# Delta attention, mixture and feed-forward: VectorE's stages dealt anew over a batch's four steps, last expert loads unpaced

## The edit

In the first place of a step `back_tok` moves one step later, `norms` moves from the second place of the `UNPACK` step to the first place of the next one, and the solve steps are cut 0-1, 2-7, 8-10, 11-14 instead of 0-3, 4-6, 7-10, 11-14, with `back_turned` going to the second place of `BACK`. The last product of `norms` becomes `scale_lower`. On SyncE five paced pieces of two experts' second layer (576, 576, 384, 576 and 576 KB) become one load of 1,536 KB and one of 1,152 KB, both unpaced.

```diff
--- before.py
+++ after.py
@@ -363,12 +363,10 @@
                 first_layer_sent.extend(sent)
         sp.wait_ge(join_full, NTILE)
         sp.wait_ge(early_ready, NTILE)
-        for f in (slice(0, 3), slice(3, 6), slice(6, 8)):
-            paced(part_of_second, 0, f)
+        all_sent.extend(sent)
+        load_expert(sp, w2_sb[0], w2, 0, w2_loaded[0])
         sp.wait_ge(u_full, NTILE)
-        for f in (slice(2, 5), slice(5, 8)):
-            paced(part_of_second, 1, f)
-        all_sent.extend(sent)
+        load_piece(sp, w2_sb[1], w2, 1, slice(2, 8), w2_loaded[0])
 
     def on_gpsimd(pool):
         nc.gpsimd.memset(k_raw[:, :, :, D:], 0.0).then_inc(pads_ready, 1)
@@ -863,6 +861,8 @@
             then(8)
             dve.wait_ge(inv_clear, m + 1)
             nc.vector.tensor_copy(diagonal(inv), small[:, 8, :]).then_inc(solve, 1)
+
+        def scale_lower(m):
             own = small[:, 8, :].rearrange("p (r i) -> p r i", r=2).unsqueeze(3).to_broadcast([P, 2, HALF, HALF])
             nc.vector.tensor_tensor(scaled[:], lower_halves, own, ALU.mult).then_inc(solve, 1)
 
@@ -938,14 +938,16 @@
                                         mixed[:, 0:DM], ALU.subtract).then_inc(resid_ready, 1)
             early_reads(g)
             early_part(g)
+            if (m := batch_at(g, BACK - 1)) is not None:
+                back_tok(m)
             if (m := batch_at(g, UNPACK)) is not None:
                 unpack(m)
             if (m := batch_at(g, SOLVE_A)) is not None:
-                solve_steps(m, 0, 4)
+                norms(m)
             if (m := batch_at(g, SOLVE_B)) is not None:
-                solve_steps(m, 7, 11)
+                solve_steps(m, 2, 8)
             if (m := batch_at(g, BACK)) is not None:
-                back_turned(m)
+                solve_steps(m, 11, HALF - 1)
             if 0 <= g < NTILE - 1:
                 dve.wait_ge(dS_full, g + 1)
                 dve.wait_ge(state_ready, 4 * g + 4)
@@ -954,14 +956,14 @@
                     own = state[par * SECOND:(par + 1) * SECOND, two:two + 2, :, par * D:(par + 1) * D]
                     gain = deep[par * SECOND:(par + 1) * SECOND, two:two + 2, 0:DM].rearrange("p b (h r d) -> p b h r d", r=2, d=D)
                     nc.vector.tensor_tensor(own, own, gain[:, :, :, par, :], ALU.add).then_inc(state_ready, 1)
-            if (m := batch_at(g, UNPACK)) is not None:
-                norms(m)
             if (m := batch_at(g, SOLVE_A)) is not None:
-                solve_steps(m, 4, 7)
+                scale_lower(m)
+                solve_steps(m, 0, 2)
             if (m := batch_at(g, SOLVE_B)) is not None:
-                solve_steps(m, 11, HALF - 1)
+                solve_steps(m, 8, 11)
             if (m := batch_at(g, BACK)) is not None:
-                back_tok(m)
+                back_turned(m)
+
 
     banks = [deep[:, b] for b in range(B)] + [mixed, kept, *turned]
     handed = dict(banks=banks, y_full=y_full, turn_full=turn_full, logits_kept=logits_kept,
@@ -1362,7 +1364,7 @@
             turned_c(n)
         for i in range(2):
             pe.wait_ge(handed["piece_loaded"][i], 16 * handed["all_sent"][i])
-        pe.wait_ge(w2_loaded[0], 2 * 16)
+        pe.wait_ge(w2_loaded[0], 4 * 16)
         pe.wait_ge(hT_read, 2)
         experts_out(0, 0, KE // 2)
         turned_hidden(1)
```

## The program it belongs to

```python
# attention, per (batch, head); q, k, v are (4, 8, 768, 48)
k_n = k / (norm(k) + 1e-6)
for t in range(S):
    y[t] = q[t] @ state
    v_old = state.T @ k_n[t]
    state = state + beta[t] * outer(k_n[t], v[t] - v_old)
# soft mixture, x = y as (3072, 384); 8 experts of 4 slots, F = 1024
logits = x @ phi
d = exp(logits - logits.max(0)); d /= d.sum(0) + 1e-9
slot_in = d.T @ x                       # 32 slots
slot_out[e] = relu(slot_in[e] @ w1[e]) @ w2[e]
c = exp(logits - logits.max(1)); c /= c.sum(1) + 1e-9
x = c @ slot_out
# feed forward, d_ff = 2048
h = x @ w_in
out = maximum(0.01 * h, h) @ w_out
```

## Where the time went without the edit

| What | Value |
|---|---|
| measured, median of 3 runs | 573.14 us (lowest 563.84, highest 1585.0) |
| profiled execution, own time | 570.97 us |
| profiled execution, span | 569.2 us |
| PE, DVE, ACT, POOL busy | 510.7, 339.6, 273.8, 143.7 us |
| mean granted TensorE clock | 0.924 of 2.4 GHz |
| granted clock 100-120, 120-140, 140-160 us | 1.00, 0.83, 0.97 |
| granted clock 160-180, 180-200, 200-220, 220-240 us | 0.77, 0.74, 0.74, 0.74 |
| DMA rate 260-270, 270-280, 280-290 us | 209, 211, 234 GB/s |
| DMA rate 290-300, 300-310, 310-320 us | 377, 372, 379 GB/s |
| PE idle at L1343 (second expert product) until a DMA of expert weights landed | 11.2 us, once |
| VectorE, 16-row solve steps n = 8 to 10, and n = 11 to 14 | 1.9 us, 2.1 us |
| VectorE, L888 `inv_t`, L893 `inv_tok`, L867 `scaled` | 1.96, 1.12, 0.69 us |

### Its profile

The page is one execution under the profiler, slowest core; times in us unless marked ns, Lnnn a source line. Parts: engine busy times, 40 slices in busy tenths (PEclk is TensorE's granted clock), DMA queues, the critical chain, the costliest instruction groups (busy, mean ns, idle before and its releaser), DMA issues.

```text
span 569.2 us, 19792 instructions
## 1 busy us (share of the span) xinstructions
PE 510.7 (90%) x8282; PEld 441.7 (78%) x8282; DVE 339.6 (60%) x676; ACT 273.8 (48%) x614; POOL 143.7 (25%) x202
## 2 busy tenths in 40 slices
PE   7878988989978977888994796999999999999997
PEld 4566777778877867777641266999999999999997
DVE  3897779577757577443562148565565565655653
ACT  5874756557735523343320054454454544544542
POOL 9953354443524424451000316000000000000000
PEclk9997999979969768776998798999999999999999
DMA  9943244553322134556799920010010010100101
GB/s 145 166 72 62 51 81 76 99 131 66 66 45 64 22 90 125 163 168 235 224 319 372 381 77 2 1 56 0 0 55 0 0 55 0 55 0 0 55 1 55
DMA packets 91242, 51.74 MB, mean 91 GB/s; under 512 B 72576, under 2 KB 86048, under 8 KB 91168
## 3 DMA queue, kind: packets, MB, share of 16 engines
q1 hardware_dynamic: 87296, 48.47, 32.7%
q0 software_dynamic: 1152, 1.59, 1.6%
q10 hardware_dynamic: 2720, 0.59, 0.8%
HBM read 45.91 MB, written 4.72 MB: 89 GB/s over the span
## 4 chain that ended last, share of the span: by engine, by line
PE 74%; DVE 13%; DMA 4%; issue 4%; ACT 2%; POOL 2%; SPq 1%; DVEq 0%; ACTq 0%; POOLq 0%
PE turned L1489 6%; PE turned L1491 6%; PE turned L1490 6%; PE deep L533 5%; PE deep L1474 4%; PE turned L559 3%; DMA w<-in_moe_w_dram 3%; PE mixed L1489 3%; PE mixed L1490 3%; PE kept L1489 3%; PE kept L1491 3%; PE kept L1490 3%; PE mixed L1491 3%; PE mixed L451 3%; PE turned L486 3%
## 5 line engine op out<-in xcount | busy, mean ns | idle before, releaser
L1532 DVE TENSOR_TENSOR g_full<-leaked,deep 128x512 f32<-128x512 f32 x96 | 66.0, 688 | 91.2 <-ACT leaked L1507 90.7
L1507 ACT ACTIVATE leaked<-deep 128x512 f32<-128x512 f32 x96 | 57.4, 599 | 105.8 <-PE deep L1474 105.8
L956 DVE TENSOR_TENSOR state<-state,deep 64x384 f32<-64x384 f32 x92 | 50.8, 552 | 48.2 <-PE deep L533 45.9
L1537 DVE TENSOR_TENSOR g_lo<-g_full,g_hi 128x512 fp32r<-128x512 f32 x96 | 70.9, 738 | 0.2
L1490 PE MATMUL turned<-w_lo,g_hi 128*128 128x384 f32 x192 | 64.3, 335 | 0.0
L1489 PE MATMUL turned<-w_hi,g_hi 128*128 128x384 f32 x192 | 64.3, 335 | 0.0
L1491 PE MATMUL turned<-w_hi,g_lo 128*128 128x384 f32 x192 | 64.3, 335 | 0.0
L1512 ACT CAST g_hi<-g_full 128x512 fp32r<-128x512 f32 x96 | 58.8, 612 | 3.6 <-DVE g_full L1532 3.6
L500 PE MATMUL mixed<-resid,whole_t 64*64 64x48 f32 x736 | 30.0, 235 | 16.7 <-DVE resid L936 15.3
L500 PEld LDWEIGHTS mixed<-resid,whole_t 64*64 64x64 f32 x736 | 27.1, 150 | 21.6 <-issue 21.4
L1474 PE MATMUL deep<-c_stack,m_stack 128*128 (+1 forms) x96 | 37.9, 399 | 0.0
(11 more groups left out here) (208 smaller groups left out, 1208.5 us busy)
## 6 DMA issues: line engine op xcount, KB each, us to landing
w<-in_moe_w_dram SPq DMA_DIRECT2D x24, 512.0 KB, 4.4
w<-in_moe_w_dram SPq DMA_DIRECT2D x5, 1536.0 KB, 16.4
v_raw<-in_v_dram SPq DMA_DIRECT2D x96, 48.0 KB, 2.1
out_dram<-out_sb SPq DMA_DIRECT2D x24, 192.0 KB, 1.9
k_raw<-in_k_dram SPq DMA_DIRECT2D x88, 48.0 KB, 3.1
w<-in_moe_w_dram SPq DMA_DIRECT2D x6, 576.0 KB, 4.9
w_in_sb<-in_moe_w_in_dram SPq DMA_DIRECT2D x4, 768.0 KB, 12.8
w_out_sb<-in_moe_w_out_dram SPq DMA_DIRECT2D x4, 768.0 KB, 12.5
```

The lines of the kernel that those rows point to most:

```text
L956: nc.vector.tensor_tensor(own, own, gain[:, :, :, par, :], ALU.add).then_inc(state_ready, 1)
L1507: nc.scalar.mul(leaked[k % 2][:], h_ps[k % SLOTS][:], LEAK).then_inc(scaled_done, 1)
L1532: nc.vector.tensor_tensor(g_full[k % 2][:], leaked[k % 2][:], h_ps[k % SLOTS][:], ALU.max).then_inc(max_done, 1)
L1537: nc.vector.tensor_tensor(g_lo[slot][:], g_full[(k - 1) % 2][:], g_hi[slot][:].bitcast(F32), ALU.subtract).then_inc(lo_done, 1)
```

## Measured

Run time went down by 2.2%.

| What | Before | After |
|---|---|---|
| median of 10 runs each | 571.91 us | 554.10 us |
| ratio after to before, 95% interval | | 0.9775, 0.9728 to 0.9821 |
| ratio of the two medians | | 0.969 |
| profiled execution, own time / span | 570.97 / 569.2 us | 558.49 / 556.7 us |
| first / last residual (L936) starts | 50.30 / 268.91 us | 52.17 / 256.60 us |

The account below looks back on a forecast made before the run. The prediction took TensorE to bound most attention-loop steps and VectorE one in four, with the second expert product waiting for weights. From 571.5 us it took 8 (loop) and 5 (loads): 558.5 us, range 551 to 568.

Parts of the forecast that it names:

- Norms in the wrong place: Attention loop, one step of four: VectorE runs norms between state add and next residual, losing some 3 us, four times.
- New work ahead of residuals: Second places of loop steps: moved work costs some 0.5 us five times and 0.2 in the others, 3 to 4 us.
- Those six solve steps: Emptied second place behind the residual: six solve steps were said to fit, as norms do in a 4.7 us window.
- A third taken off: Attention loop: net 12 us cut to 8, since a fuller TensorE may be granted less clock.
- The forecast net of 12 us: Attention loop: gain left after the 3 to 4 us cost of moved work, before a third is taken off.
- Five unpaced pieces: Expert weight loads: 2.75 MB would take 7 us, not about 12; the second expert product gets all 5 us.
- The gains add up: Loop and loads: weights are issued by the loop's progress, so the gains of 8 and 5 us both count.
- the sum of 13 us: Whole kernel: 8 us from the loop and 5 us from the loads, taken off 571.5 us.

## Afterwards

### Why the prediction was right in its sum, and where a step of it failed

The main cause: the kernel got 12.9 us faster by the ratio, 17.8 us by the medians of all runs (554.1 against 571.9), above all because in four steps VectorE no longer ran the norms of a batch between its state add and the next residual, the subtraction that TensorE waits for. The attention loop shrank from 218.6 to 204.4 us. With the norms alone put back there, the last residual came 9.4 us later again and the kernel took 566.4 us by the median. Of the 14.2 us only 3.9 are less idle time of TensorE; 10.3 are less busy time for the same matmuls, at a granted clock of 0.90 in place of 0.85. The time forecast was 558.5 us, 13 us below 571.5, and the measured one is 554.1.

1. **Norms in the wrong place, some 3 us in each of four steps: right, with a part of it not theirs alone.** Those four steps went from 44.0 to 31.4 us, 3.1 us each. With the norms alone put back they took 39.6 us, 2.0 us more each, and the steps behind them 43.6 us in place of 39.9. The ratio of that kernel to before, 0.990 (0.977 to 1.003), is too wide to show the loss by itself; the trace and the medians show it.
2. **New work ahead of residuals costs 3 to 4 us: too small.** Of 15.3 us that TensorE waited for residuals, 9.0 stayed, where the forecast left 3 to 4. The steps that now hold solve steps 2 to 7 grew most, from 35.7 to 40.5 us in four. Those six solve steps had been counted to fit behind the residual. In the trace they collide with GpSimd's product for the mask: the two instructions of the last of them take 0.66 and 1.25 us in one such step, for 0.29 undisturbed, and in all four such steps VectorE comes to the state add with no idle time ahead of it.
3. **A third taken off because a fuller TensorE may be granted less clock: this step failed, in sign.** The forecast net of 12 us was cut to 8; the loop gave 14.2, and its clock rose from 0.85 to 0.90. Before, the idle stretch ahead of 159.4 us was followed by 9 us at a granted clock of 0.50, 1.2 GHz. With nothing changed but products that nobody reads put into such idle stretches, the clock there stayed at 1.00, the four steps with them took 37.7 us in place of 42.9, and the kernel 561.5 us in place of 570.0 (ratio 0.993, 0.987 to 0.998). The whole loop took 207.8 us in place of 218.6; about half of that gain lies in steps that hold none of these products, and 1.1 us of it ahead of the first of them. The profile before had the evidence: the low stretch from 159.4 us begins right behind TensorE's wait of 3.3 us for a residual. The Trainium skill, "TensorE: Matmul & The Clock Gate", "What's actually happening", says that the throttled state is the default and activity lifts it; these two traces agree, 0.50 behind 3.3 us of idling and 1.00 without. Long waits are not the whole of it: in the kernel after, the clock fell to 0.50 from 120 to 130 us behind 4 us in which TensorE was busy for 2.98, with no idle time above 1.02 us.
4. **Five unpaced pieces are worth 5 us: right for the stretch behind the loop, not shown in whole times.** From the last residual to the second expert product it took 47.4 us before and 42.4 with the loads' change alone; with VectorE's new order, 51.5 with paced loads (only two pieces under way at a time) and 46.3 with unpaced ones. In whole times the loads' change alone gave 568.0 against 573.8 us by the medians, but a ratio of 1.0006 (0.995 to 1.006), which leaves 5 us out.
5. **The gains add up because the loads are issued by the loop's progress: the loads' 5 us did add, the loop's gain did not come through whole.** With the new order alone the loop ended 9.4 us earlier, but the first load of a whole expert was issued only 5.2 us earlier, the second expert product began only 5.3 us earlier, and TensorE waited 14.5 us for weights in place of 11.2. With unpaced loads the paced part that is left ahead of them took 32.1 us with the old order and 32.6 with the new. With seven eighths of the second layer's weights of four experts left out, the stretch behind the loop was 39.5 us with the old order and 38.8 with the new: it was the stream that held 4 us back. The loads' 5 us gave them back, so that the second expert product began 13.4 us earlier: 12.3 of the earlier loop end and 1.1 of the stretch.

So the sum of 13 us was near by luck in part, as its errors cancel: the loop gained 6 us more than forecast, 2 us were lost ahead of the first residual (which no run ties to the change), and 4 went to the stream. What an execution gains by the clock differs: the undisturbed runs of the kernel after go from 550.5 us at a mean clock of 0.960 to 556.2 us at 0.948 and 558.5 us at 0.936.

### What to carry to other kernels

In a loop handed from engine to engine, work with slack belongs behind the hand-over that the busiest engine waits for, and it has to fit into the wait that follows, other engines' interference counted. Price an idle stretch of TensorE by its length and by the clock in the stretch behind it: here the 9 us behind 3.3 us of idling ran at half clock. When a loop gets faster, look at the stream that must be done behind it: what does not start as much earlier keeps a part of the gain.

### What the runs showed of the hardware

- Useless matmuls made a kernel faster: with four fillings, 3.7 us long where the trace was read, the four steps that hold them took 37.7 us in place of 42.9, and the kernel 561.5 us in place of 570.0. The loop's granted clock differed little between profiled executions of one order: 0.85 in three with the old order, 0.90, 0.90 and 0.92 with the new, 0.88 with the norms alone put back, 0.96 with the fillings.
- VectorE's small products and differences (L878, L881) are stretched while GpSimd runs a two-input operation. The timeline of VectorE of the kernel after:

```profile
131.51 0.29 DVE L881 TENSOR_TENSOR inv<-inv,product 128x126 f32<-128x126 f32 x1
131.83 0.66 DVE L878 TENSOR_TENSOR product<-scaled,inv 128x128 f32<-128x128 f32 x1
132.52 1.25 DVE L881 TENSOR_TENSOR inv<-inv,product 128x128 f32<-128x128 f32 x1
133.78 2.30 DVE L958 TENSOR_TENSOR state<-state,deep 64x384 f32<-64x384 f32 x4
```

and of GpSimd at that time:

```profile
131.73 0.61 POOL L393 TENSOR_TENSOR bridge<-gram,constants 128x256 f32<-128x256 f32 x1 [6.08 <-PE turned L473]
132.30 1.32 POOL L422 TENSOR_TENSOR m_ring<-m_ring,constants 128x512 f32<-128x512 f32 x1
```

The difference that starts at 132.52 ends at 133.77, just behind GpSimd's product, which ends at 133.62. The Trainium skill, "SBUF — State Buffer", "SBUF: two separate sides", says that VectorE with two inputs in SBUF and a GpSimd operation that reads SBUF take a shared pair of ports exclusively, the loser blocking; the rows agree, and no run here took GpSimd's product away to show it.
- From 260 us on, two paced pieces under way moved 203 to 242 GB/s and unpaced loads 368 to 385 GB/s, in the 10 us stretches of all eight kernels that hold one kind alone.
